# Attention that keeps its x rows on chip, sums its state in PSUM without decay, and leaves the row transposes to the first expert choice

## The chip, the cores and the metric

The kernel runs on one core of a Trainium2 chip. The metric is the device time of one execution in microseconds (us), as a median over runs. Engines are called PE (TensorE), ACT (ScalarE), DVE (VectorE), POOL (GpSimd) and SP (SyncE, which here only issues DMAs).

## The reference, cut to what matters

Three layers run one after the other. Attention is linear with a decay per head: a state of 64 x 64 per batch and head is carried over 768 positions.

```
state = gamma * state + k_t (outer) v_t          # per batch (4) and head (8), D = 64
y_t   = scale * q_t @ state
x     = y, as 3072 token rows of 512
# first expert layer: 8 experts, each takes 384 tokens
logits = x @ w_gate                              # 512 x 8
# all (token, expert) logits in falling order: a token goes to the first expert that still has room
out[e's tokens] = relu(x @ w1[e]) @ w2[e]        # 512 -> 1024 -> 512
# second layer, the same for all tokens
h = x @ w_in                                     # 512 -> 2048
y = elu(h) @ w_out                               # 2048 -> 512
```

## The kernel before, in words

**Attention** works on 24 tiles of 128 positions, six for each of the four batches ("chunks"). For tile n PE does, in this order: the transposition of the rows of tile n-2 (`transpose_x`), the scores q·k of tile n+1 (`score`), the sum k·v of the tile (`add_state`), the gate logits of tile n-2 (`gate`), and the output of tile n (`attend`: the carried state times the decayed q, unless the tile opens a batch, then the masked scores times v). The output comes out as x transposed (features on partitions) in a PSUM bank. ACT rounds it to bf16 (`round_high`), copies it to `x_T` (two buffers, `keep_xT`), evicts the transposed rows of tile n-2 to `x_out` (two buffers, `evacuate_x`), rounds a middle part (`round_middle`), stores the rows to `x_rows` in HBM (`store_x`) and rounds a piece of `w_in` (`split_w_in`). DVE subtracts the rounded parts (`take_rest`, `take_low`), masks the scores with a decay table (`mask_scores`), sums the logits (`keep_logits`) and makes the next state (`next_state`: the decayed old state plus what `add_state` left in bank 5). POOL multiplies k, q and the old state with their decay tables (`decay_k`, `decay_q`, `decay_state`) and makes the low part of the `w_in` piece.

SP issues all loads in the order of the code: qk and kv of a tile (512 KB each, three buffers each), pieces of `w_in`, and behind the last of them the whole of `w_out` (4 MB, into `w_out_raw`). Each load waits until its buffer is free.

**First choice.** Which expert closes first, and with which tokens, is found by a search over 8 digits. In each round PE counts with 24 small matmuls (`count`), DVE tests, PE spreads the result (`spread`), DVE picks the digit and makes new masks. Then PE does `totals`, `bases` and `index_group`; SP loads the first half of the expert's w1 and w2 as soon as the expert is known (`load_expert`); POOL gathers its 384 rows from `x_rows` (`gather`), which needs all rows stored. While the gather runs, PE repeats a matmul of no use seven times (`keep_clock`).

**Experts.** Then eight slots run, each with 24 steps of matmuls in three passes (high x high, high x low, low x high). The choices of the later experts run beside them.

All engines run programs written out by hand; semaphores order them. The engines take their instructions in program order, so an instruction that waits holds what is behind it on its engine.

Of the kernel before, what the change touches and what calls it, by code (L numbers as in the profile page):

```python
# [34 lines left out]
def shape_tables(B, H, S, D, E):  # L35
# [9 lines left out]
    q_decay = gamma[head][:, :, None] ** (s[None, None, :] + 1.0) * scale  # L45
    k_decay = gamma[None, :] ** (P - 1.0 - s[:, None])
    s_decay = gamma[head] ** P
# [13 lines left out]
        "decay": decay[:, by_half].reshape(P, -1),  # L61
        "q_decay": q_decay.reshape(P, -1),
        "k_decay": k_decay.reshape(P, -1),
        "s_decay": s_decay.reshape(P, -1),
# [30 lines left out]
def build(nc, dims, qk, kv, w_gate, w1, w2, w_in, w_out, consts, out, cols):  # L95
# [17 lines left out]
    ROWS = P // E  # L113
    assert CPB - 2 == N2 // B and D == 64 and H * D == DM == 512 and N1 == 8 and N2 == 16 and TB == 3 and TILES % 2 == 0
# [3 lines left out]
    with ExitStack() as ctx:  # L118
# [27 lines left out]
        def sb_early(name, shape, dt=F32):  # L146
# [9 lines left out]
        state_dec = sb_early("state_dec", [P, PAIRS, P])  # L156
        x_T = [sb_early(f"x_T{r}", [P, DM]) for r in range(2)]
        x_out = [sb_early(f"x_out{r}", [P, DM]) for r in range(2)]
# [67 lines left out]
        iota_first = o_rows[:, 0, 0:P * TPG // 2].bitcast(F16).rearrange("p (q t) -> p q t", t=TPG)  # L226
# [8 lines left out]
        c_ld, tables_ld, gate_ld = sem("c_ld"), sem("tables_ld"), sem("gate_ld")  # L235
# [3 lines left out]
        w1_ld, w2_ld = sem("w1_ld"), sem("w2_ld")  # L239
        w1_rest_ld, w2_rest_ld = sem("w1_rest_ld"), sem("w2_rest_ld")  # L240
        qk_ld = [sem(f"qk_ld{r}") for r in range(3)]
        kv_ld = [sem(f"kv_ld{r}") for r in range(3)]
        x_st = [sem(f"x_st{r}") for r in range(2)]
        sc_done, masked = sem("sc_done"), sem("masked")
        kdec_ok, qdec_ok, sdec_ok, st_done, state_ok = (
            sem("kdec_ok"), sem("qdec_ok"), sem("sdec_ok"), sem("st_done"), sem("state_ok"))
# [52 lines left out]
        def decays(n):  # L299

            return sum(goes_on(m) and not opens(m) for m in range(n))

# [4 lines left out]
        def xT_bank(n):  # L307

            return bank[(4, 7)[n % 2]]

# [13 lines left out]
        def _(sp):  # L324
# [7 lines left out]
            def load_kv(n):  # L332

                wait(sp, av_done, n - 2)
                then_plain(sp)
                sp.dma_start(kv_in[n % 3].rearrange("p a c -> p (a c)"), kv[n]).then_inc(kv_ld[n % 3], 16)
# [5 lines left out]

            for n in range(TILES):
                load_qk(n)
                if n == 0:
                    sp.dma_start(tables[:, :], consts[:, n_const:]).then_inc(tables_ld, 16)
                load_kv(n)
                if n == 0:
                    sp.dma_start(cst[:, :], consts[:, 0:n_const]).then_inc(c_ld, 16)
                    sp.dma_start(w_gate_sb[:, :, :], w_gate.rearrange("(k p) e -> p k e", p=P)).then_inc(gate_ld, 16)  # L350
                if feature_tile(n) is not None:
                    load_w_in(feature_tile(n))
            for f in range(N2):
                sp.dma_start(w_out_raw[:, f, :], w_out[f * P:f * P + P, :]).then_inc(wres_ld, 16)

            def load_expert(s):
# [11 lines left out]
                if isinstance(s, int):  # L368

                    load_tiles(0, N1 // 2, w1_ld, w2_ld)  # L370
                    sp.wait_ge(rows_moved, 16 * TB)
                    load_tiles(N1 // 2, N1, w1_rest_ld, w2_rest_ld)
# [4 lines left out]
            load_expert(0)  # L377
            with sp.Fori(0, E - 1) as j:
# [8 lines left out]
        def _(pe):  # L387
# [16 lines left out]
            def add_state(n):  # L404
# [30 lines left out]
            def transpose_x(n):  # L435

                pe.wait_ge(xt_sb, n + 1)
                wait(pe, lg_ev, n)
                for j in range(KT):
                    last = nc.tensor.transpose(bank[6][:, P * j:P * j + P], x_T[n % 2][:, P * j:P * j + P], const("ident"))  # L440
                last.then_inc(tr_done, 1)

            def gate(n):

                if n < TILES - 1:
                    pe.wait_ge(x_ev, n + 1)
# [854 lines left out]
```

## Time and profile before

| what | before |
| --- | --- |
| median of 3 runs | 1025.45 us (1024.79 to 1025.71) |
| profiled execution | 1025.47 us, of which the span is 1023.7 us |
| PE busy in the span | 977.5 us (95%) |
| DVE, ACT, POOL busy | 650.5, 505.5, 389.4 us |
| DMA | 87.54 MB, mean 86 GB/s |

Times inside the profile count from the span's start. The profiled execution takes 1.77 us more than its span; that part lies around the program.

### The profile page before, as it was taken

How to read it: one execution, taken by the hardware profiler on the slowest of the kernel's cores; microseconds unless marked ns; L12 is line 12 of the kernel's file. 1: busy time of each engine (PE TensorE's matmuls, PEld its weight loads, DVE VectorE, ACT ScalarE, POOL GpSimd, SP SyncE). 2: the span in 40 equal slices, each digit the busy share in tenths (PEclk: the TensorE clock that was granted, in tenths of full speed). 3: DMA queues.
4: the chain of work that ended last, by engine and by line, in shares of the span. 5: the costliest groups of instructions: out<-in, count | busy, mean ns of one | idle time of the engine just before them, and what ended most of it. 6: DMA issues, size and time to landing. Idle time of an engine off the chain costs nothing. (4 is left out here: it accounts for less than half of the span.)

```text
span 1023.7 us, 19223 instructions
## 1 busy us (share of the span) xinstructions
PE 977.5 (95%) x6652; PEld 873.5 (85%) x6652; DVE 650.5 (64%) x1625; ACT 505.5 (49%) x1025; POOL 389.4 (38%) x316
## 2 busy tenths in 40 slices
PE   7999739999999999999999999999999999999996
PEld 5888627988998899889988999899988998899995
DVE  5777767668566857676667666766677566742321
ACT  3555403365636563556345644555355536563653
POOL 5767402234332434243423342344234423433333
PEclk9999858999999999999999999999999999999999
DMA  8999804032001400050004100410041002200000
GB/s 321 324 327 327 309 31 165 1 119 78 2 28 49 146 0 31 0 191 4 31 0 164 31 31 0 164 31 31 0 164 31 31 0 108 86 0 32 1 1 31
DMA packets 32757, 87.54 MB, mean 86 GB/s; under 512 B 3280, under 2 KB 3408, under 8 KB 32720
## 3 DMA queue, kind: packets, MB, share of 16 engines
q1 hardware_dynamic: 25424, 68.16, 18.8%
q0 software_dynamic: 3840, 12.59, 3.8%
q10 hardware_dynamic: 3456, 6.29, 1.6%
q8 instruction: 24, 0.39, 0.1%
q14 instruction: 13, 0.11, 0.0%
HBM read 74.44 MB, written 12.58 MB: 85 GB/s over the span
## 5 line engine op out<-in xcount | busy, mean ns | idle before, releaser
L559 PE MATMUL bank<-sb_yTh,sb_w_in_h 128*128 128x384 f32 x512 | 177.1, 346 | 0.0
L1242 POOL TENSOR_TENSOR sb_wb0l<-sb_w_out_raw,sb_wb0h 128x512 fp32r<-128x512 f32 x64 | 89.9, 1405 | 219.1 <-ACT sb_wb0h L654 219.1
L561 PE MATMUL bank<-sb_yTh,sb_w_in_l 128*128 128x384 f32 x512 | 172.4, 337 | 0.0
L560 PE MATMUL bank<-sb_yTl,sb_w_in_h 128*128 128x384 f32 x512 | 171.9, 336 | 0.0
L1242 POOL TENSOR_TENSOR sb_wb1l<-sb_w_out_raw,sb_wb1h 128x512 fp32r<-128x512 f32 x64 | 87.9, 1373 | 143.8 <-ACT sb_wb1h L654 143.6
L1058 DVE SCALAR_TENSOR_TENSOR bank<-bank,sb_h_pos 128x384 f32<-128x384 f32 x128 | 72.2, 564 | 93.4 <-ACT bank L740 90.5
L736 ACT ACTIVATE sb_h_neg<-bank 128x384 f32<-128x384 f32 x128 | 62.7, 490 | 77.8 <-PE bank L561 76.6
L559 PEld LDWEIGHTS bank<-sb_yTh,sb_w_in_h 128*128 128x128 f32 x512 | 96.5, 188 | 2.5
L560 PEld LDWEIGHTS bank<-sb_yTl,sb_w_in_h 128*128 128x128 f32 x512 | 96.4, 188 | 2.4
L561 PEld LDWEIGHTS bank<-sb_yTh,sb_w_in_l 128*128 128x128 f32 x512 | 96.1, 188 | 0.0
L1242 POOL TENSOR_TENSOR sb_wb1l<-sb_w_raw,sb_wb1h 128x512 fp32r<-128x512 f32 x32 | 41.2, 1286 | 93.1 <-ACT sb_wb1h L654 93.1
L1242 POOL TENSOR_TENSOR sb_wb0l<-sb_w_raw,sb_wb0h 128x512 fp32r<-128x512 f32 x32 | 41.2, 1287 | 78.6 <-ACT sb_wb0h L654 78.4
L740 ACT ACTIVATE bank<-sb_h_neg 128x384 f32<-128x384 f32 x128 | 63.5, 496 | 4.0
L737 ACT ACTIVATE sb_h_pos<-bank 128x384 f32<-128x384 f32 x128 | 62.7, 489 | 0.0
L559 PE MATMUL bank<-sb_xTh,sb_wa0h 128*128 128x384 f32 x128 | 44.9, 351 | 0.4 <-DVE sb_xTl L1123 0.4
L559 PE MATMUL bank<-sb_xTh,sb_wa1h 128*128 128x384 f32 x128 | 44.9, 351 | 0.0
L654 ACT ACTIVATE sb_hid2h<-bank 128x384 fp32r<-128x384 f32 x48 | 23.6, 491 | 40.6 <-DVE bank L1058 40.1
L560 PE MATMUL bank<-sb_xTl,sb_wa1h 128*128 128x384 f32 x128 | 43.2, 338 | 0.0
L561 PE MATMUL bank<-sb_xTh,sb_wa1l 128*128 128x384 f32 x128 | 43.2, 338 | 0.0
L561 PE MATMUL bank<-sb_xTh,sb_wa0l 128*128 128x384 f32 x128 | 43.2, 337 | 0.0
L560 PE MATMUL bank<-sb_xTl,sb_wa0h 128*128 128x384 f32 x128 | 43.1, 337 | 0.0
L1225 POOL DMA_INDIRECT sb_xg<-x_rows,sb_idx_next x24 | 23.2, 967 | 49.0 <-DVE sb_idx_next L1020 44.1
(257 smaller groups left out, 2647.1 us busy)
## 6 DMA issues: line engine op xcount, KB each, us to landing
sb_w_raw<-in_moe_w SPq DMA_DIRECT2D x14, 2048.0 KB, 10.5
sb_qk_in<-in_qk SPq DMA_DIRECT2D x24, 512.0 KB, 6.9
sb_kv_in<-in_kv SPq DMA_DIRECT2D x24, 512.0 KB, 5.7
x_rows<-sb_x_out ACTq DMA_DIRECT2D x24, 256.0 KB, 6.2
sb_w_in_raw<-in_w_in SPq DMA_DIRECT2D x16, 256.0 KB, 5.9
sb_w_out_raw<-in_w_out SPq DMA_DIRECT2D x16, 256.0 KB, 7.2
sb_w_raw<-in_moe_w SPq DMA_DIRECT2D x4, 1024.0 KB, 6.3
sb_tables<-in_consts SPq DMA_DIRECT2D x1, 774.0 KB, 5.0
```

The costliest lines, as they stand in the source:

```text
L559: mm(o, high[:, j, :], a[0][:, j, :], start=(j == 0), stop=False)
L560: mm(o, high[:, j, :], a[1][:, j, :], start=False, stop=False)
L561: last = mm(o, low[:, j, :], a[0][:, j, :], start=False, stop=(j == KT - 1))
L654: return nc.scalar.activation(o, i, ACT.Copy)
L736: nc.scalar.activation(h_neg[i % 2][:, :], h, ACT.Relu, scale=-1.0).then_inc(neg_ok, 1)
L737: nc.scalar.activation(h_pos[i % 2][:, :], h, ACT.Relu).then_inc(neg_ok, 1)
L740: nc.scalar.activation(h, h_neg[i % 2][:, :], ACT.Exp, scale=-1.0).then_inc(exp_ok, 1)
L1058: vec.scalar_tensor_tensor(out=h, in0=h, scalar=1.0, in1=h_pos[i % 2][:, :], op0=ALU.subtract, op1=ALU.add).then_inc(elu_ok, 1)
L1225: gp.indirect_dma_start(out=xg[:, t, :], out_offset=None, in_=x_rows[:, :], in_offset=bass.IndirectOffsetOnAxis(ap=idx_next[:, t:t + 1], a ...
L1242: gp.tensor_tensor(wb[i % 2][1][:, :], raw, wb[i % 2][0][:, :].bitcast(F32), ALU.subtract).then_inc(wb_lo, 1)
```

## The change

- The rows are no longer transposed tile by tile. x_T of all 24 tiles stays on chip: 16 tiles in `w_out_raw`, eight in `x_late`. PE transposes tiles 0 to 10 behind the last `attend` (five of them ahead of the last `gate`), 11 to 18 one by one behind the `spread` of each digit round, 19 ahead of `totals`, 20 and 21 ahead of `bases`, 22 and 23 ahead of `index_group`. ACT evicts and stores them then, through four buffers (in the memory of the scores) and four PSUM banks; the store of a tile is issued behind the eviction of the next.
- The state is summed over the chunks of a batch in bank 5 and never decayed: k is scaled by gamma to the power (384 - position), q by gamma to the power (position - 384), with tables for each chunk (`k_decay` for six chunks, `q_decay` for five; the latter come in five loads of 256 KB). `decay_state` (POOL) and `next_state` (DVE) go; ACT copies bank 5 to the state (`keep_state`, two copies of 64 x 256). `add_state` moves behind `attend`.
- Rounding of `w_in` comes a tile later on ACT and two tiles later on POOL. SP loads qk one tile ahead of kv.
- `w_out` is loaded behind the weights of the first expert, which come in three parts (tiles 0 to 2, 3 and 4, 5 to 7) in place of two halves; the last two parts wait for the gather, as the second half did. ACT waits for `w_out` where it needs it.
- The loop over the digits is written out on PE and DVE; the first part of the sort for 20 tiles (`best_experts`, `stands`, `make_keys`) runs inside the last tiles of attention (before: for 22 tiles, behind them), and four tiles are left for the end in place of two. DVE's first slot stands ahead of its loop.

On PE, a middle tile before, in program order (`sb_x_T`: the transposition of the rows of tile n-2; `sb_qk_in`: scores; `sb_k_dec`: add_state; `sb_x_part`: gate; `sb_q_dec` and `sb_scores`: attend):

```order
L440 MATMUL bank<-sb_consts,sb_x_T 128x128 x4
L400 MATMUL bank<-sb_qk_in 128x128 x8
L412 MATMUL bank<-sb_kv_in,sb_k_dec 64x64 x8
L451 MATMUL bank<-sb_w_gate_hm,sb_x_part0h 128x16 x4
L451 MATMUL bank<-sb_w_gate_hm,sb_x_part0m 128x16 x4
L453 MATMUL bank<-sb_w_gate_l,sb_x_part0h 128x8 x4
L456 MATMUL bank<-sb_w_gate_hm,sb_x_part0l 128x8 x4
L426 MATMUL bank<-sb_q_dec,sb_state 128x128 x4
L430 MATMUL bank<-sb_scores,sb_kv_in 64x128 x8
```

The same tile on PE now:

```order
L414 MATMUL bank<-sb_qk_in 128x128 x8
L465 MATMUL bank<-sb_w_gate_hm,sb_x_part0h 128x16 x4
L465 MATMUL bank<-sb_w_gate_hm,sb_x_part0m 128x16 x4
L467 MATMUL bank<-sb_w_gate_l,sb_x_part0h 128x8 x4
L470 MATMUL bank<-sb_w_gate_hm,sb_x_part0l 128x8 x4
L441 MATMUL bank<-sb_q_dec,sb_state 128x128 x4
L445 MATMUL bank<-sb_scores,sb_kv_in 64x128 x8
L426 MATMUL bank<-sb_kv_in,sb_k_dec 64x64 x8
```

The four matmuls of the transposition are gone, and add_state stands last instead of ahead of the gate.

On PE, between the last `attend` and the second digit round, now (`sb_w_out_raw` holds x_T, so those rows are transposes; `sb_mask` is `count`, `sb_full` is `spread`):

```order
L445 MATMUL bank<-sb_scores,sb_kv_in 64x128 x8
L465 MATMUL bank<-sb_w_gate_hm,sb_x_part0h 128x16 x4
L465 MATMUL bank<-sb_w_gate_hm,sb_x_part0m 128x16 x4
L467 MATMUL bank<-sb_w_gate_l,sb_x_part0h 128x8 x4
L470 MATMUL bank<-sb_w_gate_hm,sb_x_part0l 128x8 x4
L455 MATMUL bank<-sb_consts,sb_w_out_raw 128x128 x20
L465 MATMUL bank<-sb_w_gate_hm,sb_x_part1h 128x16 x4
L465 MATMUL bank<-sb_w_gate_hm,sb_x_part1m 128x16 x4
L467 MATMUL bank<-sb_w_gate_l,sb_x_part1h 128x8 x4
L470 MATMUL bank<-sb_w_gate_hm,sb_x_part1l 128x8 x4
L455 MATMUL bank<-sb_consts,sb_w_out_raw 128x128 x24
L509 MATMUL bank<-sb_mask,sb_stand 8x15 x24
```

Before, one transposition (tile 23) stood between the last two gates, and `count` followed the last gate; now 5 tiles stand ahead of the last gate and 6 behind it.

On ACT, a middle tile before, and now (`sb_x_part0h`: round_high; `sb_x_out` and the DMA: rows of an earlier tile; now `sb_state` is keep_state and `sb_w_out_raw` keep_xT):

```order
L654 ACTIVATE sb_x_part0h<-bank 128x512
L654 ACTIVATE sb_x_T<-bank 128x512
L654 ACTIVATE sb_x_out<-bank 128x512
L654 ACTIVATE sb_x_part0m<-bank 128x512
L681 DMA x_rows<-sb_x_out 128x512
L654 ACTIVATE sb_w_in_h<-sb_w_in_raw 128x4x128
```

```order
L676 ACTIVATE sb_x_part0h<-bank 128x512
L676 ACTIVATE sb_state<-bank 64x4x64 x2
L676 ACTIVATE sb_w_out_raw<-bank 128x512
L676 ACTIVATE sb_x_part0m<-bank 128x512
L676 ACTIVATE sb_w_in_h<-sb_w_in_raw 128x4x128
```

One eviction and the store go, two copies of half the partitions come in behind round_high.

The diff, cut to its core:

```diff
-        x_T = [sb_early(f"x_T{r}", [P, DM]) for r in range(2)]
-        x_out = [sb_early(f"x_out{r}", [P, DM]) for r in range(2)]
+        x_late = sb_early("x_late", [P, TILES - N2, DM])
+        x_T = [w_out_raw[:, n, :] if n < N2 else x_late[:, n - N2, :] for n in range(TILES)]
+        x_out = [scores[r // 2][:, 512 * (r % 2):512 * (r % 2) + 512] for r in range(4)]
...
+    FIRST = (3, 5)
...
+            load_qk(0)
+            at = cols["q_decay"][0]
+            sp.dma_start(tables[:, 0:at - n_const], consts[:, n_const:at]).then_inc(tables_ld, 16)
             for n in range(TILES):
-                load_qk(n)
+                if n < TILES - 1:
+                    load_qk(n + 1)
+                load_kv(n)
+                if n < CPB - 1:
+                    load_q_table(n)
...
             sp.wait_ge(lg_done, TILES)
             load_expert(0)
+            sp.wait_ge(tr_done, N2)
+            for f in range(N2):
+                sp.dma_start(w_out_raw[:, f, :], w_out[f * P:f * P + P, :]).then_inc(wres_ld, 16)
...
-                    last = mm(bank[5][half(h), D * (h // 2):D * (h // 2) + D], k_dec[n % 2][:, c], v_in[:, c], start=True, stop=True)
+                    last = mm(bank[5][half(h), D * (h // 2):D * (h // 2) + D], k_dec[n % 2][:, c], v_in[:, c],
+                              start=(opens(n) and h < 2), stop=True, skip_group_check=True)
...
                 pe.wait_ge(xt_sb, n + 1)
-                wait(pe, lg_ev, n)
+                wait(pe, x_ev, n - 3)
...
+            def keep_state(n):
+
+                act.wait_ge(st_done, states(n + 1))
+                for z in (slice(0, D), slice(D, P)):
+                    last = copy(state[(n + 1) % 2][z, :, z], bank[5][z, 0:PAIRS * D].rearrange("p (j d) -> p j d", j=PAIRS))
+                last.then_inc(state_ok, 1)
...
                 act.wait_ge(tr_done, n + 1)
-                wait(act, x_st[n % 2], 16 * (n // 2))
-                copy(x_out[n % 2][:, :], bank[6][:, :]).then_inc(x_ev, 1)
+                wait(act, x_st[n % 4], 16 * (n // 4))
+                copy(x_out[n % 4], bank[n % 4][:, :]).then_inc(x_ev, 1)
...
-            with pe.Fori(0, DIGITS) as n:
+            pe.wait_ge(lg_ev, TILES - 1)
+            for n in range(DIGITS):
                 count(n)
                 spread(n)
+                transpose_x(11 + n)
+            transpose_x(19)
             totals(0)
+            for n in range(20, 22):
+                transpose_x(n)
             bases(0)
+            for n in range(22, TILES):
+                transpose_x(n)
...
+            for n in range(1, TILES):
+                evacuate_x(n)
+                store_x(n - 1)
             store_x(TILES - 1)
...
+                if n == TILES - 3:
+                    dve.wait_ge(lg_ev, TILES - 4)
+                    best_experts(early_tiles)
+                if n == TILES - 2:
+                    stands(early_tiles)
+                if n == TILES - 1:
+                    make_keys(early_tiles)
+            take_rest(TILES - 1)
+            masks_of(slice(0, HALF)).then_inc(mask_half_ok, 1)
             take_low(TILES - 1)
...
-            pool.wait_ge(x_st[0], 16 * (TILES // 2))
-            pool.wait_ge(x_st[1], 16 * (TILES // 2))
+            for r in range(4):
+                pool.wait_ge(x_st[r], 16 * (TILES // 4))
+            pool.wait_ge(win_lo, N2)
```

## Rows read from the trace of the kernel before

**Rows 1.** Stretches of the program: length, busy us of each engine, PE clock, DMA.
```profile
20.00:118.00 98.00, 96.11 (x1516) 82.63 (x1513) 72.36 (x164) 52.95 (x99) 72.43 (x65) 1.00 0.94 324
118.00:130.00 12.00, 4.67 (x81) 3.80 (x80) 8.39 (x41) 2.77 (x5) 1.27 (x1) 0.67 0.58 217
130.00:146.00 16.00, 6.84 (x177) 5.31 (x176) 8.95 (x47) 0.00 (x0) 0.00 (x0) 0.50 0.00 0
146.00:165.00 19.00, 11.09 (x53) 6.40 (x53) 14.58 (x61) 2.24 (x5) 3.06 (x3) 0.64 0.47 153
165.00:1013.00 848.00, 841.54 (x4656) 763.24 (x4656) 534.45 (x1294) 440.21 (x906) 301.71 (x234) 1.00 0.14 50
```

**Rows 2.** PE in time order, one tile: start, us, instructions.
```profile
27.40 0.66 PE L440 MATMUL bank<-sb_consts,sb_x_T 128*128 128x128 f32 x4
27.98 1.16 PE L400 MATMUL bank<-sb_qk_in 64*128 64x128 f32 x16
29.08 0.69 PE L412 MATMUL bank<-sb_kv_in,sb_k_dec 128*64 128x64 f32 x16
...
30.11 1.14 PE L426 MATMUL bank<-sb_q_dec,sb_state 128*128 128x128 f32 x8
31.18 1.09 PE L430 MATMUL bank<-sb_scores,sb_kv_in 128*64 128x128 f32 x16
32.20 0.66 PE L440 MATMUL bank<-sb_consts,sb_x_T 128*128 128x128 f32 x4
```

**Rows 3.** POOL in time order at the start, with the idle time before.
```profile
11.14 1.04 POOL L1188 TENSOR_TENSOR sb_k_dec<-sb_kv_in,sb_tables 128x512 f32<-128x512 f32 x1 [2.29 <-DMA sb_kv_in<-in_kv]
12.15 1.26 POOL L1196 TENSOR_TENSOR sb_q_dec<-sb_qk_in,sb_tables 128x512 f32<-128x512 f32 x1
```

**Rows 4.** Short stretches, columns as in rows 1: load rate and PE clock.
```profile
3.00:12.00 9.00, 7.20 (x66) 4.35 (x66) 2.27 (x4) 0.00 (x0) 1.89 (x2) 1.00 1.02 395
122.00:124.00 2.00, 0.00 (x0) 0.00 (x0) 1.80 (x7) 0.00 (x0) 0.00 (x0) 0.54 0.90 338
155.00:159.00 4.00, 3.95 (x13) 2.13 (x12) 3.06 (x14) 1.07 (x2) 1.78 (x2) 0.50 0.59 198
160.00:163.00 3.00, 3.00 (x9) 1.19 (x7) 2.54 (x8) 0.00 (x0) 0.58 (x1) 1.00 0.66 175
```

**Rows 5.** ACT in time order: a middle tile and the last one.
```profile
27.51 0.60 ACT L654 ACTIVATE sb_x_part1h<-bank 128x512 bf16<-128x512 f32 x1 [2.28 <-PE bank L430]
28.01 0.59 ACT L654 ACTIVATE sb_x_T<-bank 128x512 f32<-128x512 f32 x1
...
125.83 0.60 ACT L654 ACTIVATE sb_x_out<-bank 128x512 f32<-128x512 f32 x1 [4.10 <-PE bank L440]
```

**Rows 6.** PE in time order, from the end of attention to the first expert.
```profile
116.56 0.26 PE L451 MATMUL bank<-sb_w_gate_hm,sb_x_part1h 128*128 128x16 bf16 x4 [1.09 <-ACT sb_x_out L654]
...
118.04 1.09 PE L430 MATMUL bank<-sb_scores,sb_kv_in 128*64 128x128 f32 x16
...
129.55 0.46 PE L493 MATMUL bank<-sb_mask,sb_stand 128*8 128x15 bf16 x12 [2.33 <-DVE sb_mask L908]
...
133.52 0.76 PE L493 MATMUL bank<-sb_mask,sb_stand 128*8 128x15 bf16 x24 [0.93 <-DVE sb_mask L908]
...
135.65 0.76 PE L493 MATMUL bank<-sb_mask,sb_stand 128*8 128x15 bf16 x24 [0.93 <-DVE sb_mask L908]
...
150.34 0.18 PE L520 MATMUL bank<-sb_row_tot,sb_lower_b 128*128 128x2 bf16 x1 [2.87 <-DVE sb_row_tot L980]
...
155.38 7.65 PE L467 MATMUL bank<-sb_consts 128*128 128x448 f32 x14
163.33 1.53 PE L540 MATMUL bank<-sb_consts,sb_xg 128*128 128x128 f32 x12 [0.30 <-DMA sb_xg<-x_rows,sb_idx_next]
```

**Rows 7.** Landing of the 24 stores of rows, and the start of the gather on POOL.
```profile
DMA to landing us min/median/max: 2.0/6.2/7.6
...
156.91 1.13 POOL L1225 DMA_INDIRECT sb_xg<-x_rows,sb_idx_next  x1 [37.60 <-DVE sb_idx_next L1020]
```

More of the change, by code:

```diff
@@ L297, in inters @@
             return sum(not opens(m) for m in range(n))
-        def decays(n):
-            return sum(goes_on(m) and not opens(m) for m in range(n))
         def feature_tile(n):
@@ L334, in load_kv @@
                 wait(sp, av_done, n - 2)
+                wait(sp, st_done, states(n - 2))
                 then_plain(sp)
@@ L471, in _ @@
             score(0)
-            for n in range(TILES + 1):
-                if n == 2:
-                    pe.wait_ge(c_ld, 16)
-                if n >= 2:
-                    transpose_x(n - 2)
+            for n in range(TILES):
                 if n < TILES - 1:
                     score(n + 1)
-                if n < TILES and goes_on(n):
-                    add_state(n)
+                if n == 2:
+                    pe.wait_ge(gate_ok, 1)
                 if n >= 2:
                     gate(n - 2)
-                if n < TILES:
-                    attend(n)
-            transpose_x(TILES - 1)
+                attend(n)
+                if goes_on(n):
+                    add_state(n)
+            pe.wait_ge(c_ld, 16)
+            gate(TILES - 2)
+            for n in range(0, 5):
+                transpose_x(n)
             gate(TILES - 1)
+            for n in range(5, 11):
+                transpose_x(n)
             def count(n):
@@ L690, in _ @@
                     round_high(n - 1)
-                    keep_xT(n - 1)
-                if n >= 2:
-                    evacuate_x(n - 2)
-                if n >= 1:
-                    round_middle(n - 1)
-                if n >= 2:
-                    store_x(n - 2)
-                if n < TILES and feature_tile(n) is not None:
-                    split_w_in(feature_tile(n))
-            evacuate_x(TILES - 1)
+                    if goes_on(n - 1):
+                        keep_state(n - 1)
+                    if n < TILES:
+                        keep_xT(n - 1)
+                        round_middle(n - 1)
+                    else:
+                        evacuate_x(0)
+                        round_middle(n - 1)
+                        keep_xT(n - 1)
+                if n >= 1 and feature_tile(n - 1) is not None:
+                    split_w_in(feature_tile(n - 1))
+            for n in range(1, TILES):
+                evacuate_x(n)
+                store_x(n - 1)
             store_x(TILES - 1)
@@ L1140, in _ @@
             masks_of(last_tiles).then_inc(mask_ok, 1)
-            for half_key in range(2):
-                with dve.Fori(0, DIGITS // 2 - 1) as m:
-                    chain.enter(m, 2)
-                    pred(m + half_key * (DIGITS // 2))
-                    pick(m + half_key * (DIGITS // 2))
-                    chain.leave(DIGITS // 2 - 1)
-                pred((half_key + 1) * (DIGITS // 2) - 1)
-                pick((half_key + 1) * (DIGITS // 2) - 1, again=False)
-                if half_key == 0:
+            for n in range(DIGITS):
+                pred(n)
+                pick(n, again=(n % (DIGITS // 2) < DIGITS // 2 - 1))
+                if n == DIGITS // 2 - 1:
                     to_low_half()
@@ L1171, in _ @@
             step(1, 1, None, 0)
-            with dve.Fori(0, E - 1) as j:
+            slot(0, True)
+            with dve.Fori(0, E - 2) as j:
                 chain.enter(j, SLOT_LINKS)
-                slot(j, True)
-                chain.leave(E - 1)
+                slot(j + 1, True)
+                chain.leave(E - 2)
             slot(E - 1, False)
```

176 lines of the change are left out of this document (83 added, 93 removed).

## The prediction, made before the changed kernel was run

> **What bounds the kernel now.** I read the stretches of the program first [rows 1]. From 165 to 1013 us PE is busy 841.5 of 848 us at clock 1.00. The change leaves these matmuls as they are, so whatever is won or lost before the first expert moves the end by as much. In attention (20 to 118 us) PE is busy 96.1 of 98 us, DVE and POOL 72.4 us each, ACT 53.0 us: PE sets the pace. The DMA is at 0.94 there with 324 GB/s, so it has to be followed too. In the digit rounds (130 to 146 us) it is the other way round: PE is busy 6.8 of 16 us at clock 0.50, ACT and DMA do nothing. The order of PE's instructions shows the size of the gap [rows 6]: a round takes 2.13 us (133.52 to 135.65), and in 0.93 us of it PE waits for DVE's masks. The change takes PE work out of the full stretch and puts it into the empty one.
>
> **Attention, tile by tile.** From one transposition to the next a tile takes 32.20 - 27.40 = 4.80 us [rows 2]: transposition 0.58, scores 1.10, add_state and gate 1.03, state times q 1.07, scores times v 1.02. Ahead of the last attend stand the transposes of tiles 0 to 21, so 22 x 0.58 = 12.8 us go. PE also waited 1.09 us for the eviction of rows ahead of that attend [rows 6]; the wait goes with its cause. Sum 13.9 us.
>
> What could take it back, in order:
>
> The state now comes by way of ACT. After attend(n-1) ACT does round_high (0.50 us from its start to the next instruction, 27.51 to 28.01 [rows 5]) and then two copies of 64 x 256. No row shows such a copy. Below, it costs 0; above, the 0.50 us of a copy of 128 x 512; I take 0.3, since it has half the columns. With 0.2 us for the two handovers (an estimate) the state is there 0.5 + 0.6 + 0.2 = 1.3 us after the end of attend, at most 1.7. PE has add_state, scores and gate in between, 2.13 us [rows 2]. It is hidden. In the last tile there are no scores, PE gets there after 1.03 us, and waits 0.3 to 0.7: I take 0.4.
>
> The loads of attention are 25.2 MB of q, k and v, 4.2 MB of w_in and 2.1 MB of tables (1.05 MB more than before): 31.5 MB. The stores of rows (6.3 MB) and w_out (4.2 MB) leave the stretch. At 395 GB/s, the rate with loads alone [rows 4], they take 80 us, at the mixed 324 GB/s 97 us, both less than the some 105 us that are left for PE. Hidden; without that cover, below some 300 GB/s, each further 3 GB/s would cost 1 us.
>
> At the start the loads are in another order. kv of tile 1 landed at 11.14 us [rows 3] with 3.14 MB up to it; now 3.68 MB stand up to it, 1.4 us more at 395 GB/s. The decays of k and q follow (11.14 to 13.4 before, so now to 14.8), and attend(1) waits for them. Against that, qk now comes a tile ahead of kv, so that scores no longer wait. Between 1.4 us lost and as much won I take 0.
>
> POOL loses one instruction of some 1 us per tile and DVE its step of the state; neither engine is on the path, nothing is won by it. The parts of the sort inside the last tiles fit in DVE's idle quarter [rows 1].
>
> Attention: 13.9 - 0.4 = 13.5 us. The last attend, which ended at 118.04 + 1.09 = 119.13 us [rows 6], should end at 105.6.
>
> **From there to the first count.** Before, count had all its masks at 129.55, which is 10.42 us after that end. Now two chains run. DVE's: round_high and take_rest of tile 23, round_middle, take_low, then PE's last gate, which stands behind five transposes (gate 0.4 at 0.4 us, transposes 0.8 to 3.7, gate to 4.2), then some 0.35 us for the logits and 2.4 us of sort and masks for four tiles (the same instructions for two tiles kept PE waiting 2.33 us [rows 6]): 6.95 us. ACT's: it evicts tile 0, rounds tile 23, keeps it, splits the last w_in piece and then evicts one tile per 0.5 us. The second eviction ends at 4.0; only then the first store is issued. Tile 4 goes into the buffer of tile 0, so it waits for that landing, 2.0 us at best, 6.2 in the median of before, when the queues were full [rows 7]. Now nothing else is in the queues; I take 2.0. Eviction 4 ends at 6.6, 6 at 7.6; the tenth transposition after the first needs it and ends at 8.5. PE runs in order: count waits for that, not for the masks. 10.42 - 8.5 = 1.9 us won; from 3.5 (if stores land faster) to 0.9 (a landing of 3 us).
>
> **The digits.** A transposition stands in the gap of 0.93 us per round. At clock 1.00 it takes 0.58, and count gets a little faster (0.76 at clock 0.50 [rows 6]; the bound is half of it, I allow 0.1): up to 1.1 us won in eight rounds. At clock 0.50 it takes twice 0.58 and sticks out by some 0.2: 1.5 us lost. I take 0. Written-out loops: 0. Two transposes ahead of bases and two behind fit in 2.87 us [rows 6].
>
> **The gather.** It started at 156.91 us [rows 7], 6.6 us after bases (150.34). It needs all stores. Transposition 23 ends 1.3 us after bases, its eviction 1.85, its store is issued at 2.3; the loads of the expert (now 1.6 MB) run at the same time. With landings of 2.0 to 6.2 us it is 2.3 us early or 1.9 us late. I take 0.3 us lost.
>
> **First slot.** The parts of w1 and w2 that wait for the gather and w_out behind them are 6.8 MB, 17 us at 395 GB/s. w_out is first needed at the ninth step, more than 30 us on. 0.
>
> **Sum.** 13.5 + 1.9 + 0 - 0.3 = 15.1 us off the profiled 1025.47: 1010.4 us. The profiled execution and the median of 1025.45 agree to 0.02 us, so I predict **1010.4 us**. The bounds together give 1006 (1.4 + 1.6 + 1.1 + 0.3 better) to 1015 (1.4 + 0.3 + 1.0 + 1.5 + 1.6 worse, not all at once).
>
> **The rivals.**
>
> The clock in front of the experts. In 122 to 124 us, with PE idle, the clock is 0.54; keep_clock starts at 155.38 and the clock is still 0.50 in 155 to 159, with PE busy throughout, and 1.00 from 160 [rows 4]. keep_clock ends at 163.03, 0.3 us before the rows come [rows 6]. If PE, busier in the rounds, reaches keep_clock at full clock, those 7.65 us, some 4.3 of them at half speed, shrink to about 5.5, and PE idles 2.4 us before the rows come. If the clock falls there, the first expert runs its first 4 to 5 us at half speed, 2.2 us lost: 1012.6 us. Against it: PE's idle 1.09 us ahead of 116.56 [rows 6] left the clock at 1.00 (20 to 118 us [rows 1]). Chance 0.14. [...]
>
> Transposes at half clock. If the clock falls right after the last attend, eleven transposes ahead of count take 0.58 more each (6.4 us, of which 2 hide behind evictions) and the rounds lose 1.5: 1010.4 + 4.4 + 1.5 = 1016.3 us. For it: 0.67 in 118 to 130 [rows 1]; against: that fall came with PE idle, and now PE is busy there. 0.07.
>
> The change does not shorten a tile. The state copy (or late kv) takes the place of the transposition as PE's wait, in 20 of 24 tiles: at 0.3 us each 6 us, 1016.4 us. The copy would have to take 0.6 us; a copy with twice the columns takes 0.50. 0.08.
>
> Slower than before: the stores set the pace. Each is issued behind the eviction of the next tile and frees its buffer on landing, so three tiles take one landing L plus 0.55 us, and the 24th lands 8.5 + 8 L after the last attend. The gather comes 36.2 us after it by my sum; it started 37.8 us after it before. At L = 2.0 this gives 24.5, no matter. Above 3.5 us it decides, above (37.8 + 13.5 - 8.5) / 8 = 5.4 us the kernel is slower than before. At 6.2 us [rows 7]: 58.1 - 51.3 = 6.8 us slower, 1032.3 us. Against it: the 6.2 is from full queues, and in 130 to 146 us there is no traffic at all [rows 1]. 0.04.
>
> **How the numbers follow.** My forecast, by itself 1007 to 1013, holds 0.62; better than that (evictions hide, full clock in the rounds) 0.05; the rivals 0.14, 0.07, 0.08, 0.04. The range 1006 to 1015 holds the forecast, the first rival and most of the better case and leaves out the rest. Only the stores lead to no gain: slower by over 0.2% (2.1 us, about what a measurement of this kernel can tell from no change) 0.03, within it 0.02, faster 0.95.
>
> **What the changed profile would show.** Right: transposes gone from the tiles, 4.2 us per tile, last attend ending near 105.6; first count 8 to 9 us later, waiting behind a transposition that waits for an eviction that waits for a store; rounds of 2.0 to 2.3 us with PE clock above 0.5; gather near 142; PE full from about 150. Wrong: PE waiting in each tile for ACT's state or for kv; landings of rows above 3.5 us; a clock of 0.5 in the first expert; the gather waiting for stores by more than 1 us; ACT or POOL waiting for w_out or the third part of the weights in the first slot.

## The result, and the profile after

The changed kernel takes 1018.68 us (median of 5 runs, 1015.80 to 1021.19) against 1025.43 us before: ratio 0.9932, 95% interval 0.9915 to 0.9950. The prediction of 1010.4 us (1006 to 1015) was too low by 8.3 us. The profiled execution took 1019.31 us, 1017.5 us of it span, so 6.2 us of the forecast 15.1 came.

The stretches again, columns as in [rows 1]:

```profile
20.00:107.00 87.00, 84.08 (x1472) 76.95 (x1472) 61.06 (x135) 57.01 (x117) 57.27 (x49) 0.99 0.81 289
107.00:118.00 11.00, 9.17 (x110) 8.40 (x106) 7.60 (x29) 8.17 (x16) 2.55 (x2) 0.84 0.48 176
118.00:134.00 16.00, 12.91 (x206) 9.87 (x207) 8.93 (x47) 4.97 (x9) 0.00 (x0) 0.67 0.44 160
165.00:1013.00 848.00, 838.23 (x4633) 759.06 (x4631) 531.77 (x1288) 438.30 (x901) 303.78 (x236) 1.00 0.15 53
```

PE's work did move: it is busy 12.9 of 16 us in the digit rounds (6.8 before), and attention is shorter. A tile of PE, in time order:

```profile
29.70 1.14 PE L441 MATMUL bank<-sb_q_dec,sb_state 128*128 128x128 f32 x8
30.77 1.09 PE L445 MATMUL bank<-sb_scores,sb_kv_in 128*64 128x128 f32 x16
31.69 0.63 PE L426 MATMUL bank<-sb_kv_in,sb_k_dec 128*64 128x64 f32 x16
32.25 1.16 PE L414 MATMUL bank<-sb_qk_in 64*128 64x128 f32 x16
...
33.76 1.14 PE L441 MATMUL bank<-sb_q_dec,sb_state 128*128 128x128 f32 x8
```

From one attend to the next it is 33.76 - 29.70 = 4.06 us, against 4.80 before [rows 2]: 0.74 us less, 0.58 of it the transposition. Of the rest, 0.10 is scores times v, which takes 0.92 to its successor (31.69 - 30.77) instead of 1.02, now that add_state follows it, and 0.06 is add_state and gate. No run shows why these got shorter.

The start of attention, PE, then POOL:

```profile
15.94 1.13 PE L441 MATMUL bank<-sb_q_dec,sb_state 128*128 128x128 f32 x8 [2.56 <-DVE sb_scores L870]
17.00 1.55 PE L445 MATMUL bank<-sb_scores,sb_kv_in 128*64 128x128 f32 x16
18.33 1.07 PE L426 MATMUL bank<-sb_kv_in,sb_k_dec 128*64 128x64 f32 x16
19.33 1.89 PE L414 MATMUL bank<-sb_qk_in 64*128 64x128 f32 x16
```

```profile
13.53 1.04 POOL L1216 TENSOR_TENSOR sb_k_dec<-sb_kv_in,sb_tables 128x512 f32<-128x512 f32 x1 [3.03 <-DMA sb_kv_in<-in_kv]
14.53 1.26 POOL L1225 TENSOR_TENSOR sb_q_dec<-sb_qk_in,sb_tables 128x512 f32<-128x512 f32 x1
```

The second attend waits 2.56 us. The profile names DVE, but the time fits POOL: kv of tile 1 lands at 13.5 instead of 11.1 [rows 3], k is decayed first, and q is ready at 14.53 + 1.26 = 15.79. Then PE runs at half clock (0.57 in 17 to 21 us): scores take 1.89 instead of 1.16. POOL's, SP's and PE's waits from 11 to 104 us (total, times, longest):

```profile
POOL sb_k_dec L1216 <- DMA sb_kv_in<-in_kv: 29.5, 16, 3.2
```

```profile
SPq L276 <- POOL sb_q_dec L1225: 44.4, 17, 5.3
```

```profile
PE bank L441 <- POOL sb_q_dec L1225: 1.7, 3, 1.2
```

Before, POOL waited for kv twice (3.5 us). Three of POOL's waits reach PE in the middle of attention (1.7 us).

The end of attention and the way to the first expert on PE, to be held against [rows 6]:

```profile
106.41 1.09 PE L445 MATMUL bank<-sb_scores,sb_kv_in 128*64 128x128 f32 x16
...
112.73 4.48 PE L455 MATMUL bank<-sb_consts,sb_w_out_raw 128*128 128x128 f32 x24 [0.60 <-ACT sb_scores L676]
117.14 0.76 PE L509 MATMUL bank<-sb_mask,sb_stand 128*8 128x15 bf16 x24
...
142.68 0.88 PE L545 MATMUL bank<-sb_payload,sb_onehot 128*128 128x3 f16 x12 [0.27 <-DVE sb_onehot L1035]
143.42 7.38 PE L481 MATMUL bank<-sb_consts 128*128 128x448 f32 x14
155.47 2.79 PE L556 MATMUL bank<-sb_consts,sb_xg 128*128 128x128 f32 x12 [4.67 <-DMA sb_xg<-x_rows,sb_idx_next]
...
166.59 0.23 PE L527 MATMUL bank<-sb_tally_e,sb_ones_h 128*128 128x120 f16 x1 [0.59 <-DVE sb_tally_e L935]
```

The last index group and the first tally of the kernel before:

```profile
154.64 0.88 PE L529 MATMUL bank<-sb_payload,sb_onehot 128*128 128x3 f16 x12 [0.28 <-DVE sb_onehot L1037]
...
172.55 0.23 PE L511 MATMUL bank<-sb_tally_e,sb_ones_h 128*128 128x120 f16 x1 [0.59 <-DVE sb_tally_e L937]
```

The loads of the expert on SP, the landing of the last three stores (issued 139.2 to 140.3) and of the 20 ahead of them, and the gather, which comes 4.9 us after the last index group:

```profile
137.80 0.40 SPq L375 DMA_DIRECT2D sb_w_raw<-in_moe_w  x1
138.30 0.50 SPq L376 DMA_DIRECT2D sb_w_raw<-in_moe_w  x1
```

```profile
DMA to landing us min/median/max: 7.0/7.0/7.1
...
DMA to landing us min/median/max: 2.0/2.1/3.9
```

```profile
148.49 1.13 POOL L1248 DMA_INDIRECT sb_xg<-x_rows,sb_idx_next  x1 [35.04 <-issue]
```

The profiled span, cut at the same five events (an end is start plus length of the row; the tally is a matmul of the later choices, in the first expert):

| stretch | before | after | change | forecast |
| --- | --- | --- | --- | --- |
| start to the end of the last attend | 119.13 | 107.50 | -11.63 | -13.5 |
| to the end of the last index group | 36.39 | 36.06 | -0.33 | -1.9 |
| to the gather | 1.39 | 4.93 | +3.54 | +0.3 |
| to the transposes of the gathered rows | 6.42 | 6.98 | +0.56 | 0 |
| to the first tally | 9.22 | 11.12 | +1.90 | 0 |
| to the end of the span | 851.2 | 850.9 | -0.3 | 0 |

From the end of the last attend to the first tally this is 53.42 us before and 59.09 now: the changed kernel is 11.6 us ahead at the end of attention and gives 5.7 of them back.

### The profile page after: what moved, and what is told of

It is laid out like the page before. It is cut to its first block and busy times, and to the rows that moved or that the text cites. A ratio compares the mean times of both kernels' runs of the same rounds, so it can differ in the third digit from the quotient of the medians.

```text
span 1017.5 us, 19029 instructions
## 1 busy us (share of the span) xinstructions
PE 981.3 (96%) x6652; PEld 882.1 (87%) x6652; DVE 636.5 (63%) x1584; ACT 522.7 (51%) x1065; POOL 374.8 (37%) x300
## 5 line engine op out<-in xcount | busy, mean ns | idle before, releaser
L676 ACT ACTIVATE sb_wb0h<-sb_w_raw 128x512 fp32r<-128x512 f32 x32 | 20.2, 632 | 41.3 <-PE bank L591 33.8
```

The lines of the kernel that those rows point to most:

```text
L676: return nc.scalar.activation(o, i, ACT.Copy)
```

## The experiments

The theory after this profile has four parts, each with the rival that the part changes nothing (its stretch has another cause). **A**: the last stores land late because the expert's loads are on the DMA engines (3.5 us). **B**: loads of kv come late, and POOL, which decays k ahead of q, passes that on to PE (the start and 1.7 us). **C**: the clock falls while PE waits for the rows (1.9 us). **D**: the sort inside the last tiles takes longer on DVE than its instructions alone. All edits are to the changed kernel; the kernel before ran beside each group, at 1025.43 to 1025.77 us.

**A: loads held, and more loads.** e1 holds the first loads of the expert until all rows are stored; e2 loads four parts of eight instead of three.

```diff
+                    for r in range(4):
+                        sp.wait_ge(x_st[r], 16 * (TILES // 4))
                     load_tiles(0, FIRST[0], w1_ld, w2_ld)
```

```diff
-    FIRST = (3, 5)
+    FIRST = (4, 6)
```

> The loads of the first expert wait until all 24 stores of rows have landed. Theory A (the last three stores, issued at 139.2 to 140.3 us, land 7.0 us later because they share the DMA engines with the expert's 1.6 MB): they land some 2.1 us after their issue, the gather starts near 145 in place of 148.5 us, and the time falls by 2 to 5 us, less what the gather loses to the loads that now run beside it. Theory B (the gather is held by something else, such as POOL's own queue or the evictions): gather still at 148.5, time unchanged.

> The first part of the expert's weights is four tiles, 2.1 MB, as before, in place of three tiles, 1.6 MB. Theory A: half a megabyte more in front of the last stores, at some 395 GB/s 1.3 us: gather near 149.8 us, time 1 to 2 us longer. Theory B: gather at 148.5, time unchanged.

e1: 1015.91 us (1012.97 to 1020.34), ratio 0.9902 (0.9879 to 0.9924). e2: 1022.38 us (1017.54 to 1024.40), ratio 0.9963 (0.9949 to 0.9977). In e1 the last three stores landed in

```profile
DMA to landing us min/median/max: 2.0/2.1/2.3
```

and the gather came 1.44 us after the last index group (4.93 in the changed kernel), as before the change (1.39):

```profile
144.03 0.88 PE L547 MATMUL bank<-sb_payload,sb_onehot 128*128 128x3 f16 x12 [0.27 <-DVE sb_onehot L1037]
```

```profile
146.35 1.13 POOL L1250 DMA_INDIRECT sb_xg<-x_rows,sb_idx_next  x1 [31.46 <-issue]
```

In e2 it came 6.14 us after it. A holds. The rows then took 8.47 us instead of 6.98: the three transfers of the gather landed in 4.8 to 5.6 us, now that the loads ran beside them, instead of 3.5 to 3.8. From the rows to the first tally (C) it took 0.9 us less than the changed kernel. From the last attend to the first tally e1's profile takes 56.28 us instead of 59.09, 2.8 us less, as the medians do; but the medians differ by less than e1 spreads (7.4 us). In e2 the gather came 1.2 us later, and yet the same stretch is no longer (58.76): in its profile what it lost is a later end of attention (110.48), which is B's matter.

**C: the clock kept up longer**, `keep_clock(13)` instead of 7 units (a unit is two matmuls of 128x448).

> The matmul that keeps the clock up is repeated 13 times in place of 7, so that PE is busy until the rows come. Theory C (the idle 4.7 us ahead of the first expert let the clock fall to half): clock 1.00 at the start of the first expert, its first two groups of 24 matmuls take 4.2 us in place of 5.6, the 12 transposes 1.5 in place of 2.8, time 1.5 to 2.5 us shorter. Theory D (the first expert is slow for want of its operands): the same 0.52 us per matmul, time unchanged.

1019.09 us (1018.16 to 1020.85): nothing. In its profile the mechanism is there: from the rows to the first tally 9.14 us instead of 11.12. From the last attend to the first tally it takes 57.34 us, 1.75 less. But its attention ended 0.8 us later, the units ended 0.65 us behind the rows, and the spread of the changed kernel (5.4 us) covers the rest. The time shows nothing here.

**D: the sort of 20 tiles moved behind the last tile.**

```diff
-                if n == TILES - 3:
-                    dve.wait_ge(lg_ev, TILES - 4)
-                    best_experts(early_tiles)
...
             take_rest(TILES - 1)
+            dve.wait_ge(lg_ev, TILES - 4)
+            best_experts(early_tiles)
             take_low(TILES - 1)
...
+            stands(early_tiles)
+            make_keys(early_tiles)
```

> The sort of the first 20 tiles stands behind the last tile again and not inside the last tiles. Theory E (inside the tiles single DVE instructions of 0.2 to 0.4 us last up to 1.3 us, as long as POOL's instruction beside them, and hold up the chain of the tile): attention ends 1 us or more earlier, at or before 106.5 in place of 107.5 us, and the same instructions behind it take 0.2 to 0.4 us each; the first count stays within 1 us of 117.1 since 3 us of sort are now ahead of it. Theory F (DVE had room, the waits of the last tiles come from elsewhere): attention ends at 107.5, the first count comes 2 to 3 us later, time 2 to 3 us longer.

1019.21 us (1017.59 to 1021.63). The same instruction on DVE, in the changed kernel, with POOL's beside it, and in e4 with POOL idle:

```profile
100.65 1.28 DVE L881 TENSOR_TENSOR sb_pick<-sb_pick,sb_consts 128x160 f32<-128x160 f32 x1
```

```profile
100.39 1.36 POOL L1230 TENSOR_TENSOR sb_w_in_l<-sb_w_in_raw,sb_w_in_h 128x512 fp32r<-128x512 f32 x1
```

```profile
108.93 0.33 DVE L881 TENSOR_TENSOR sb_pick<-sb_pick,sb_consts 128x160 f32<-128x160 f32 x1
```

It ends at 101.93 beside an instruction of POOL that ends at 101.75: 1.28 us instead of 0.33. The Trainium skill ("SBUF — State Buffer", Who interferes with whom) says that a DVE instruction with two inputs in SBUF contends with one of POOL that reads SBUF, that the ports they share are an exclusive lock, and that the order of issue decides who waits; these rows agree (POOL's began first), and DVE's subtractions that read PSUM keep their 0.7 us beside POOL (88.75 us beside POOL's instruction of 88.61). So D holds as a mechanism. What it is worth is not shown: in e4's profile the last index group ended 0.75 us earlier (142.81), but attention alone differs by more than that between executions, and the gather, held by the stores, came 0.5 us later.

D reaches one place that matters for the first count. In the changed kernel another DVE instruction lasts 1.26 us (0.18 in e4), again to the end of one of POOL's (107.63 + 1.28). ACT then waits 1.30 us for DVE ahead of the evictions; in e4 it does not wait there (108.63). The two rows of the changed kernel:

```profile
107.67 1.26 DVE L896 TENSOR_SCALAR sb_key_s<-sb_best 128x20 int32<-128x20 int32 x1
```

```profile
110.50 0.60 ACT L676 ACTIVATE sb_x_part1m<-bank 128x512 bf16<-128x512 f32 x1 [1.30 <-DVE bank L857]
```

ACT's second eviction starts 4.5 us after the last attend in the changed kernel (111.99) and 3.2 us after it in e4 (110.11).

**B: q ahead of k on POOL**, and a rival cause at the start, the 230 KB of constants ahead of kv of tile 1.

```diff
-                if goes_on(n):
-                    decay_k(n)
                 if not opens(n):
                     decay_q(n)
+                if goes_on(n):
+                    decay_k(n)
```

```diff
-                    sp.dma_start(cst[:, :], consts[:, 0:n_const]).then_inc(c_ld, 16)
+                if n == 1:
+                    sp.dma_start(cst[:, :], consts[:, 0:n_const]).then_inc(c_ld, 16)
```

> POOL scales q of a tile ahead of k of the same tile; nothing else is changed. Theory, order on POOL: the decay of k comes first on POOL and waits for kv to land (14 of 24 tiles in the profile of the changed kernel), and the decay of q, which attend needs first, stands behind it. With q ahead the second attend starts when kv of tile 1 lands, near 13.6 us instead of 15.94, the clock does not fall in 17 to 21 us, PE's waits for the decayed q between 26 and 104 us go from 1.7 us to below 0.5, the last attend ends 3.5 to 5 us earlier, and the time falls by 3 to 5 us to 1013.7 to 1015.7, with less spread between executions than 5.4 us. Rival, the loads themselves: attend needs v of the same load, so PE waits as long, now for kv: only the 1.0 us of the decay is won at each wait, 1 to 2 us in all, 1016.7 to 1017.7. Rival, neither is on the path: 1018.7.

> The 230 KB of constants are loaded behind kv and the table of q of tile 1 instead of behind those of tile 0. Theory, order of loads at the start: kv of tile 1 lands 0.6 us earlier (230 KB at 395 GB/s), the second attend starts near 15.3 instead of 15.94; if the clock still falls 0.6 us are won (1018.1), if PE's idle time of 2.56 us falls under what it takes to lose the clock, 1.7 us (1017.0). Rival, the start does not move with the constants since kv waits for something else: 1018.7 and the second attend at 15.9.

e8: **1013.03 us** (1011.55 to 1013.28), ratio 0.9869 (0.9854 to 0.9884), 5.65 us less by an exchange of two instructions. e6: 1018.66 us (1017.14 to 1021.17); its third attend came 0.84 us earlier, but PE then waited 4.3 us for q in the middle. e8, PE at the start and in the last attend:

```profile
13.95 1.13 PE L441 MATMUL bank<-sb_q_dec,sb_state 128*128 128x128 f32 x8 [0.93 <-ACT sb_state L676]
15.01 1.09 PE L445 MATMUL bank<-sb_scores,sb_kv_in 128*64 128x128 f32 x16
...
18.00 1.14 PE L441 MATMUL bank<-sb_q_dec,sb_state 128*128 128x128 f32 x8
...
100.46 1.09 PE L445 MATMUL bank<-sb_scores,sb_kv_in 128*64 128x128 f32 x16
```

The second attend comes 2.0, the third 3.6 us earlier (21.57 in the changed kernel), at full clock, and from 26 to 97 us PE waits for nothing. POOL and SP, 11 to 104 us:

```profile
POOL sb_k_dec L1216 <- DMA sb_kv_in<-in_kv: 14.8, 8, 3.4
```

```profile
SPq L276 <- POOL sb_q_dec L1225: 17.3, 17, 2.2
```

The waits of both fell. With k first there was a ring: kv lands late, so q, behind k, is decayed late; qk's buffer is freed by that, so SP issues the next qk late, and behind it the next kv. The rival in which attend waits for v itself would have left these waits on PE; it fell. In the seven profiles with k first the last attend ended between 106.92 and 113.11 us, in the ten with q first between 101.17 and 102.33. So most of the spread of the changed kernel was this ring too.

**More transposes in the rounds.** e5 does all of 11 to 23 in the rounds (two in each of the first five), so the last stores are out ahead of the loads; e10 is e5 with q first, the sort late and ten units of keep_clock.

```diff
-                transpose_x(11 + n)
+                for m in range(11 + n + min(n, 5), 12 + n + min(n + 1, 5)):
+                    transpose_x(m)
...
```

> All transposes behind the first count stand in the eight digit rounds, two a round in the first five, one in the last three; none is left behind the rounds. Theory, late stores: the gather waits for the last three stores, which land 7.0 us after their issue beside the expert's loads; issued ahead of those loads they land in about 2 us, and the gather starts within 1.5 us of the last index group (5.8 in the changed kernel), 4 us earlier. With rounds as long as now 1014.7 to 1016; the clock then still falls or not ahead of the first expert by what PE idles. Rival, the rounds pay it back: two transposes of 0.58 do not fit in the gap of 0.93 us; each of five rounds gets 0.3 (clock 1.00) to 1.4 us (clock 0.50) longer, and at 1.4 us the gain is gone: 1018 to 1020. Rival, the landing is slow in itself: gather still 5 us behind the last index group, 1018.7.

> Four edits at once: q ahead of k on POOL, all transposes of the second half in the rounds, the sort of the first 20 tiles behind the last tile, and ten instead of seven units of work that keep the clock ahead of the gathered rows. If the four losses that the traces show are separate, they add up: 3.5 us at the start and in attention, 0.75 at the sort, 3.5 at the gather, 1 to 2 at the clock: 1009 to 1011. If the end of one is only the start of the next wait (what is won ahead of the gather is lost in the landing of stores or in longer rounds): 1012.5 to 1015. If nothing adds to the best of the single edits: as that one.

e5: 1017.17 us (1015.61 to 1018.57), ratio 0.9909 (0.9894 to 0.9924). e10: 1012.54 us (1012.13 to 1013.25), no better than e8 by more than its spread. In both the gather came 1.43 us after the last index group, so A holds by a second way. What the rounds cost hangs on the clock. First e5, whose clock is 1.00 in 123 to 132 us, then e10, where it is 0.52 in 111 to 124 us (`spread` of two rounds in a row):

```profile
123.61 0.18 PE L514 MATMUL bank<-sb_full,sb_ones_b 8*128 8x15 bf16 x1 [0.26 <-DVE sb_full L914]
...
125.76 0.18 PE L514 MATMUL bank<-sb_full,sb_ones_b 8*128 8x15 bf16 x1 [0.26 <-DVE sb_full L914]
```

```profile
114.58 0.19 PE L514 MATMUL bank<-sb_full,sb_ones_b 8*128 8x15 bf16 x1 [0.26 <-DVE sb_full L914]
...
117.62 0.19 PE L514 MATMUL bank<-sb_full,sb_ones_b 8*128 8x15 bf16 x1 [0.26 <-DVE sb_full L914]
```

2.15 us a round against 3.04 with two transposes; with one, 2.12 at full and 2.18 at half clock. e10 lost 3.9 us there (39.96 us from the last attend to the last index group, 36.06 in the changed kernel) and so gave back what it won at the gather. Why its clock stayed at half is not shown: PE was busy 11.7 of these 13 us.

e5 is worth more than its median says. Its profile has the latest end of attention of all (113.11), but the shortest way from there to the first tally: 52.96 us, against 59.09 in the changed kernel, 58.83 in e8 and 59.29 in e10. e5 with q first and nothing else was not run.

**A, B and C together.** e11 is q first and the loads held; e12 adds ten units; e13 has besides eight instead of eleven transposes ahead of the first count; e14 is e12 with `FIRST = (2, 5)`.

> q ahead of k on POOL, and the first loads of the expert held until all stores of rows have landed. Theory, two separate losses: with q ahead alone (1013.03) the gather started 6.1 us behind the last index group (137.3 to 143.4) since the last stores land slowly beside the expert's loads; held, it starts 0.5 to 2.5 us behind it, rows come 7 to 8.5 us later, near 147.5 instead of 150.1, and the time is 1010 to 1011.5, with the clock at 0.50 still in the first expert. Rival, the loads are the path: they are issued 6 us later, and the first step of the expert waits for w1 by as much as the gather wins: 1013.

> As the run with q ahead and the loads held, and ten units of work that keep the clock instead of seven. Theory, clock: PE then idles under 2 us ahead of the rows, the transposes of the gathered rows take 1.5 us instead of 2.7 and the first matmuls 0.34 instead of 0.52; 1.5 to 2 us less than without: 1008.5 to 1010. Rival: the work that keeps the clock runs beyond the arrival of the rows and gives the gain back, same as without, 1010 to 1011.5.

> As the run with q ahead, the loads held and ten units, and eight instead of eleven transposes ahead of the first count; the three stand in the first three digit rounds, two in each. Theory, the transposes ahead of count set the start of the digits: masks are there some 8.1 us after the end of the last attend, count comes 9 to 9.6 after it; count now comes 0.8 to 1.5 us earlier, and a round with two transposes at clock 1.00 takes 2.15 us as one with one does: 0.8 to 1.5 us less, 1007.5 to 1009. If the clock is at 0.50 in those rounds, each takes 3.03 us: 2.6 us lost, 1 to 2 us more than without.

> As the run with q ahead, the loads held and ten units, with two instead of three of eight parts of w1 and w2 loaded ahead of the gather (1.05 instead of 1.57 MB). Theory, bytes beside the gather: rows come up to 1.3 us earlier (0.52 MB at 395 GB/s): 1007.3 to 1009. Rival: the third part is now needed before it lands, the first expert waits for it, and nothing or up to 2 us is lost.

| run | median us (range) | ratio (95%) |
| --- | --- | --- |
| e11 | 1008.40 (1007.49 to 1010.89) | 0.9832 (0.9817 to 0.9847) |
| e12 | 1009.46 (1008.78 to 1011.13) | 0.9843 (0.9829 to 0.9856) |
| e13 | 1008.99 (1008.13 to 1009.52) | 0.9835 (0.9821 to 0.9848) |
| e14 | 1008.82 (1008.36 to 1009.21) | 0.9832 (0.9819 to 0.9846) |

A and B add up: 4.6 us from e8 to e11, and 10.3 us from the changed kernel to e11, where alone they won 2.8 and 5.65. e13's first round was done 1.9 us earlier than e12's (spread at 110.53 against 112.47 us), but its clock then fell earlier and its rounds with two transposes took up to 3.0 us; 0.5 us was left, within the spread. e14's 0.6 us is within the spread too. With fewer bytes its gathers did land sooner (3.5 to 3.7 us, 3.8 to 5.2 in e12), but the ten units ended 1.4 us behind the rows (147.50 against 146.1) and hid it. e12 was expected below e11 and is not.

**C again: four, eight and thirteen units** in the kernel of e11, and all edits with eight units (e16).

> q ahead of k on POOL, the expert's loads held behind the stores, and four units of work that keep the clock (seven: 1008.4, ten: 1009.46). Theory, the clock has a price: the four units end near 142 us, PE idles some 4 us until the rows come near 146.2 in every execution, the clock is at 0.50 in the first expert, and the time is 1010 to 1011, as in those executions with seven units in which rows came 2.5 us late (1010.6 and 1010.9), with a small spread. Rival, the clock at the first expert costs nothing that shows: 1008.4 as with seven.

> As with four units, now eight. By the theory of the clock's price the units end near 146, as the rows come: the idle time is 0 to 1.7 us, the clock stays, nothing is overrun by more than 0.3 us, 1007.5 to 1008.6, without executions near 1010.8. By the rival: 1008.4.

> As with four units, now thirteen. Both theories: work on PE beyond the arrival of the rows is paid in full. Ten units ended 0.9 us behind the rows; a unit takes 0.86 us at clock 1.00, so thirteen end 3.5 us behind them and take 2.6 us more than ten: 1011.5 to 1012.5. If the units cost nothing beyond ten, 1009.5, and the time of ten has another cause.

> q ahead of k, the loads held, eight units, eight transposes instead of eleven ahead of the first count, two instead of three parts of the weights ahead of the gather. If the gains are separate: 0.5 us (fewer transposes ahead of count) and 0.6 us (fewer bytes beside the gather) less than with eight units alone, 1006.5 to 1008. If both only move the arrival of the rows and the units of work on PE then end behind it: same as with eight units alone.

Four: 1009.43 us (1007.50 to 1010.08); eight: 1008.46 (1007.07 to 1008.72); thirteen: 1011.42 (1010.61 to 1012.01). e16: **1007.65 us** (1006.38 to 1008.39), ratio 0.9821 (0.9808 to 0.9835), the lowest median, with an interval that overlaps those of e11 and eight units. With seven and ten from above the order is 1009.43, 1008.40, 1008.46, 1009.46, 1011.42: the rise to the right is work that outlasts the arrival of the rows: ten units took 9.53 us and thirteen 11.65, so a unit at full clock takes 0.7 us and not the 0.86 that I expected; these 2.1 us are about the 2.0 between the medians. The 1.0 us on the left has the sign of the theory, but the intervals of four and eight (0.9829 to 0.9856, 0.9814 to 0.9841) overlap. The profiled execution with four units contradicts what I expected of every execution. Its transposes of the rows, then those of e11:

```profile
145.65 1.50 PE L558 MATMUL bank<-sb_consts,sb_xg 128*128 128x128 f32 x12 [3.24 <-DMA sb_xg<-x_rows,sb_idx_next]
```

```profile
147.64 1.71 PE L558 MATMUL bank<-sb_consts,sb_xg 128*128 128x128 f32 x12 [2.51 <-DMA sb_xg<-x_rows,sb_idx_next]
```

With four units PE was idle 3.24 us and the clock stayed at 1.00; in e11 it was idle 2.51 us and ran the first expert at half clock (0.50 in 150 to 152 us). So the length of the idle time alone does not decide it. The execution profiled with four units is the fastest of its five (1007.50), that of e11 one of the two slowest of its five (1010.61; the other three took 1007.49 to 1008.40). The rest have no trace, so how often the clock fell is not known. Where the clock is up, rows to first tally take 9.14 to 9.22 us (9.51 in e10, where PE waits 0.72 us for DVE); where it fell, 10.24 to 11.37.

## Why the prediction was wrong, point by point

- **"Attention: 13.9 - 0.4 = 13.5 us."** Right in its mechanism, and too small: a tile got 0.74 us shorter and not 0.58. With q first the last attend ended at 101.55 us, 17.6 us earlier than before. In the changed kernel only 11.6 us came, for the next reason. The 0.4 us for the copies of the state was about right: in e10 the last attend waits 0.53 us for them.
- **"Hidden" (the loads) and "Between 1.4 us lost and as much won I take 0" (the start).** This step failed, with some 6 us (107.50 against 101.55). Its bytes were right, but kv of tile 1 landed 2.4 us later (13.53 against 11.14) and not 1.4. Nor was the landing the whole question: I had priced the later kv as a shift of the decays, and had not asked which of the two decays PE needs first now that add_state stands behind attend. POOL kept k ahead of q; with the exchange the waits go.
- **"The parts of the sort inside the last tiles fit in DVE's idle quarter."** Wrong as argued: single instructions took 1.28 us for 0.33 beside POOL. A share of busy time does not show who holds whom. Its price in time is not shown.
- **First count 8.5 us after the last attend.** 9.64 (10.42 before): the transposes did stand ahead of count, as described, and ended 1.1 us later. The delay is there in ACT's second eviction, which ended 5.1 us after the last attend (111.99 + 0.60 - 107.50) and not 4.0: ACT had waited 1.30 us for DVE (D). Of the 1.9 us 0.8 came. By the first spread it is 0.5 (10.66 for 11.13), since before half of the first count was already done; by the last index group 0.3.
- **Digits 0.** Right: rounds of 2.12 and 2.18 us for 2.13.
- **"I take 0.3 us lost" (the gather), between "2.3 us early" and "1.9 us late".** The step that failed most clearly: 3.5 us lost. The text has the loads at the same time, and yet takes landings of 2.0 to 6.2 us from the kernel before, where nothing of 1.6 MB was issued just ahead of the last stores. They took 7.0 us. In the eleven profiles with the loads held or the stores out ahead of them the gather came 1.43 to 1.44 us after the last index group, as before the change.
- **First slot 0.** Right in its stretch (850.9 against 851.2 us).
- **The rivals.** "The clock in front of the experts" (0.14): its loss came, on top of the forecast (2.2 us, measured 1.9), but not by its way, and that is luck. It had PE reach keep_clock at full clock, do it in 5.5 us and idle 2.4. keep_clock took 7.38 us, at clock 0.50 in 143 to 147 us; PE idled 4.67 us, for the most part since the late stores held the gather (2.51 us in e11, without them). "Transposes at half clock": the clock fell (0.63 in 112 to 116 us, 0.50 from 124 us), but a round at half clock cost under 0.1 us. Ahead of count six tiles took 4.48 us for 6 x 0.58 = 3.5; how much of that is the clock and how much the evictions is open. "The stores set the pace": they landed in 2.1 us in the median while no loads ran, 3.9 at most; ACT waited for landings three times, 2.7 us, and in the rounds for PE. "The change does not shorten a tile" named late kv and, by luck, the price (6 us). It had the waits in 20 tiles; they are at the start (the third attend 3.6 us late) and in three tiles (1.7 us).

So three terms, at the start and in attention, at the gather and at the clock, were too kind by 6, 3.2 and 1.9 us, and a fourth, the tile, too harsh by 4. The way to the last index group and the rows add 1.6 and 0.6. Of the prediction's own signs of being wrong three came: landings above 3.5 us, a gather that waits for stores by more than 1 us, and a clock of 0.5 in the first expert. What stays open is the clock's price in the median.

## What to carry to other kernels

When an edit changes which operand PE needs first, look at the order of the engine that prepares both; the slower engine's program is part of the edit. A store that something waits for is priced with what is issued around it, not by its landing elsewhere; issue the bulk load behind it. In a stretch where PE waits by turns, what is won ahead of a late transfer becomes waiting time, and can cost the clock besides. And where one stretch spreads by several us, compare the profiles from its end on: e5's gain shows there more than in its median.

## What was not expected of the hardware

A store of 256 KB landed in 2.1 us (median) without loads beside it and in 7.0 us beside 1.6 MB of loads from another queue, issued 0.9 to 2.5 us ahead of it; the stores landed behind the last of those loads (146.2 against 145.9 us). A DVE instruction of 0.33 us with two inputs in SBUF lasted 1.28 us, to the end of POOL's instruction. And the clock fell after PE idled 2.51 us in one execution and stayed up after 3.24 us in another.
